# The first slot's low parts by VectorE from PSUM, and a new order for row numbers, tables and scales

## The edit

On TensorE the turning of slot 0's hidden values is done half by half, the first half between the 18th and the 19th matmul of `first_hidden`; the row-number lookup follows, then the second half, 20 matmuls of `first_results`, the turning of slot 1's rows, the last 4 matmuls, the first layer of slot 1, the turning of slot 2's rows, and only then the lookup of the scales. The low parts of slot 0's hidden values are subtracted by VectorE straight from PSUM (`low_first`), no longer by GpSimd from a copy of ScalarE's in SBUF, and that copy falls away. The same holds for the low parts of slot 2's rows. On VectorE the order is row numbers, tables, slot 1's low rows, scales; a second step of `tab_done` says that the scales are there.

```diff
--- before.py
+++ after.py
@@ -754,18 +754,19 @@
             pool.wait_ge(x2_stored, 16 * NT)
             pool.wait_ge(slot_done, 1)
             gather(1)
-            low_hidden(0)
             gather(2)
             pool.wait_ge(tab_done, 1)
             slots = pool.value_load(counts[0:1, 1:2], min_val=NT, max_val=SLOTS)
             gather(3)
 
             def slot_step(t):
-                if t < SLOTS - 1:
+                if 1 < t < SLOTS - 1:
                     low_rows(t + 1)
                 if t < SLOTS - 3:
                     gather(t + 3)
                 low_hidden(t)
+                if t == 1:
+                    pool.wait_ge(tab_done, 2)
                 scatter(t - 1)
 
             for t in range(1, NT):
@@ -1144,14 +1145,6 @@
             pe.matmul(ps[:, RANK_B[2], 0:E], upper[:, :], oh[:, NT - 1, :], start=False, stop=False)
             pe.matmul(ps[:, RANK_B[2], E:2 * E], ones[:, :], oh[:, NT - 1, :], start=False, stop=True)\
                 .then_inc(rank_done, 1)
-            first_hidden(11, FIRST_H)
-
-            pe.wait_ge(ohlo_done, len(ROUTES))
-            pe.wait_ge(sel_done, 1)
-            for t in range(NT):
-                mm = pe.matmul(ps[:, SLOT_B, 0:SCOLS], ohlo[:, t, :], sel_tok[:, t, :],
-                               start=(t == 0), stop=(t == NT - 1))
-            mm.then_inc(slots_done, 1)
             def turn_rows(t, r):
 
                 pe.wait_ge(xs_in[r], 16 * ((t - r) // 2 + r) if isinstance(t, int) else 8 * (t - r) + 16 * r)
@@ -1194,8 +1187,8 @@
                     products(ps[:, H_B + m, :], xsTh, xsTl, KT,
                              lambda c, low=0: part * W1_STRIDE + (W1P[0] // 4 + low + c * FE + m * BANK)).then_inc(h_done, 1)
 
-            def turn_hidden(t):
-                for m in range(HB):
+            def turn_hidden(t, halves=range(HB)):
+                for m in halves:
                     pe.wait_ge(h_relu, HB * t + m + 1)
                     need(pe, h_high, HB * (t - 1) + m + 1)
                     for c in range(BANK // P):
@@ -1226,22 +1219,30 @@
                     turn_rows(t + 1, r_next)
                 results(t - 1, between=lambda: turn_hidden(t))
 
-            turn_hidden(0)
+            first_hidden(11, 18)
+            turn_hidden(0, (0,))
+            first_hidden(18, FIRST_H)
+
+            pe.wait_ge(ohlo_done, len(ROUTES))
+            pe.wait_ge(sel_done, 1)
+            for t in range(NT):
+                mm = pe.matmul(ps[:, SLOT_B, 0:SCOLS], ohlo[:, t, :], sel_tok[:, t, :],
+                               start=(t == 0), stop=(t == NT - 1))
+            mm.then_inc(slots_done, 1)
+            turn_hidden(0, (1,))
+            first_results(0, 20)
+            turn_rows(1, 1)
+            first_results(20, FIRST_Y)
+            pe.wait_ge(tab_done, 1)
+            hidden(1)
+            turn_rows(2, 0)
+            slots = pe.value_load(counts[0:1, 1:2], min_val=NT, max_val=SLOTS)
+            last = pe.value_load(counts[0:1, 2:3], min_val=NT - 1, max_val=SLOTS - 1)
             pe.wait_ge(sel_done, 2)
             for t in range(NT):
                 mm = pe.matmul(ps[:, SCALE_B, 0:2 * SCOLS], ohlo[:, t, :],
                                sel[:, t, :, :].rearrange("p a s -> p (a s)"), start=(t == 0), stop=(t == NT - 1))
             mm.then_inc(slots_done, 1)
-
-            first_results(0, 10)
-            turn_rows(1, 1)
-            first_results(10, 16)
-            pe.wait_ge(tab_done, 1)
-            hidden(1)
-            turn_rows(2, 0)
-            slots = pe.value_load(counts[0:1, 1:2], min_val=NT, max_val=SLOTS)
-            last = pe.value_load(counts[0:1, 2:3], min_val=NT - 1, max_val=SLOTS - 1)
-            first_results(16, FIRST_Y)
             turn_hidden(1)
             with pe.Fori(1, NT // 2) as j:
                 slot_step(2 * j, 1)
@@ -1485,21 +1486,21 @@
                 copy_x2(t)
             copy_x2(NT - 1)
 
-            def relu(t):
+            def relu(t, halves=range(HB)):
                 first = isinstance(t, int) and t == 0
-                for m in range(HB):
+                for m in halves:
                     act.wait_ge(h_done, HB * t + m + 1)
                     need(act, h_turned, HB * (t - 1) + m + 1)
                     act.activation(hs[:, m * BANK:(m + 1) * BANK], ps[:, H_B + (HB - 1 - m if first else m), :],
                                    ACT.Relu).then_inc(h_relu, 1)
-                    if first and m == 0:
-                        exponents(1, TPB, NT)
 
             def copy_rows(t):
                 turned = ps[:, XS_B, :].rearrange("p (t n) -> p t n", n=P)
                 act.wait_ge(xs_turned, t + 1)
                 need(act, xs_split, t)
-                act.activation(xsraw[:, :, :], turned, ACT.Copy)
+
+                if not (isinstance(t, int) and t == 2):
+                    act.activation(xsraw[:, :, :], turned, ACT.Copy)
                 need(act, h_done, HB * t)
                 act.activation(xsTh[:, :, :], turned, ACT.Copy).then_inc(xs_high, 1)
 
@@ -1528,15 +1529,25 @@
                 copy_hidden(t, lambda: scale_out(t - 1, r_before))
 
             act.wait_ge(x2_stored, 16 * NT)
-            relu(0)
-            copy_hidden(0)
+            relu(0, (0,))
+            exponents(1, TPB, NT)
+            for m in range(HB):
+                if m > 0:
+                    relu(0, (m,))
+                act.wait_ge(h_turned, m + 1)
+                at = slice(m * FK // HB, (m + 1) * FK // HB)
+                act.activation(hsTh[:, at, :], ps[:, HT_B + m, :].rearrange("p (t n) -> p t n", n=P), ACT.Copy)\
+                   .then_inc(h_high, 1)
 
             act.wait_ge(xs_turned, 2)
             act.activation(xsTh[:, :, :], ps[:, XS_B, :].rearrange("p (t n) -> p t n", n=P), ACT.Copy)\
                .then_inc(xs_high, 1)
             act.wait_ge(tab_done, 1)
             slots = act.value_load(counts[0:1, 1:2], min_val=NT, max_val=SLOTS)
-            slot_step(1, 0)
+            relu(1)
+            copy_rows(2)
+            act.wait_ge(tab_done, 2)
+            copy_hidden(1, lambda: scale_out(0, 0))
             slot_step(2, 1)
             with act.Fori(1, NT // 2 - 1) as j:
                 slot_step(2 * j + 1, 0)
@@ -1930,28 +1941,25 @@
             dve.tensor_tensor(sel_tok[:, :, :], ohhi[:, :, :],
                               vals[:, :, 0].bitcast(F32).unsqueeze(2).to_broadcast([P, NT, SCOLS]), ALU.mult)\
                .then_inc(sel_done, 1)
-            after(scales(1, TPB, NT))
-            dve.tensor_tensor(sel[:, :, :, :], ohhi[:, :, :].unsqueeze(2).to_broadcast([P, NT, 2, SCOLS]),
-                              vals[:, :, 1:3].bitcast(F32).unsqueeze(3).to_broadcast([P, NT, 2, SCOLS]), ALU.mult)\
-               .then_inc(sel_done, 1)
+
+            def low_first(m):
+
+                at = slice(m * FK // HB, (m + 1) * FK // HB)
+                dve.wait_ge(h_high, m + 1)
+                dve.tensor_tensor(hsTl[:, at, :], ps[:, HT_B + m, :].rearrange("p (t n) -> p t n", n=P),
+                                  hsTh[:, at, :].bitcast(F32), ALU.subtract).then_inc(h_split, 1)
+
+            low_first(0)
             end_d = do(dve.tensor_tensor(endt[:, :], first[:, :], tiles[:, :], ALU.add))
             used_d = do(dve.tensor_scalar(used[:, :], tiles[:, :], 0.0, None, ALU.is_gt))
 
             dve.wait_ge(slots_done, 1)
             number = ps[:, SLOT_B, 0:SLOTS]
             dve.tensor_scalar(gidx[:, :], number, -1.0, 0.0, ALU.add, ALU.max).then_inc(slot_done, 1)
-            no_d = do(dve.tensor_scalar(nowhere[:, :], number, 0.0, float(2 * N), ALU.is_equal, ALU.mult))
-            dve.wait_ge(slots_done, 2)
-            sh_d = do(dve.tensor_copy(scale_h[:, :], ps[:, SCALE_B, 0:SLOTS]))
-            after(no_d)
-            do(dve.scalar_tensor_tensor(out=sidx[:, :], in0=number, scalar=-1.0, in1=nowhere[:, :],
-                                        op0=ALU.add, op1=ALU.add))
-            after(sh_d)
-            do(dve.tensor_tensor(slot[:, :], scale_h[:, :], ps[:, SCALE_B, SCOLS:SCOLS + SLOTS], ALU.add))
-
             after(end_d)
             past_d = do(dve.tensor_tensor(past[:, :, :], iota_slot[:, 0:SLOTS].unsqueeze(2).to_broadcast([P, SLOTS, E]),
                                           endt[:, :].unsqueeze(1).to_broadcast([P, SLOTS, E]), ALU.is_ge))
+            low_first(1)
             after(used_d)
             ub_d = do(dve.tensor_tensor(used_bef[:, :, :], used[:, :].unsqueeze(1).to_broadcast([P, E, E]),
                                         before[:, :, :], ALU.mult))
@@ -1993,9 +2001,27 @@
             dve.nop().then_inc(tab_done, 1)
 
 
-            dve.wait_ge(xs_high, 2)
-            dve.tensor_tensor(xsTl[:, :, :], ps[:, XS_B, :].rearrange("p (t n) -> p t n", n=P),
-                              xsTh[:, :, :].bitcast(F32), ALU.subtract).then_inc(xs_split, 1)
+            def low_rows(t):
+                dve.wait_ge(xs_high, t + 1)
```

(19 more changed lines are left out.)

## The program it belongs to

```python
def reference(**kwargs):
    ...
    attn_out = _attn_ref(**attn_kwargs)
    B, H, S, D = attn_out.shape
    x = np.ascontiguousarray(attn_out.transpose(0, 2, 1, 3)).reshape(B * S, H * D)
    x = _moe_ref(x=x, **moe_kwargs)          # dense gated layer, 512 -> 1536 -> 512
    return _moe2_ref(x=x, **moe2_kwargs)

def _moe2_ref(x, w_gate, w_output_gate, w1, w2) -> np.ndarray:
    ...
    for e in range(E):                       # E = 8, N = 1536, D = 512, F = 1024
        mask = e_idx == e
        if not mask.any():
            continue
        h = np.maximum(x[mask] @ w1[e], 0.0)
        ye = h @ w2[e]
        out[mask] = gate_w[mask, None] * eom[mask, e, None] * ye
    return out.astype(np.float32)
```

## Baseline

| what | value |
|---|---|
| median of 3 runs | 584.3 us (582.35 to 584.85) |
| the profiled execution's own time | 582.43 us |
| its span in the profile | 580.7 us |
| TensorE matmuls busy | 562.6 us (97%) |
| VectorE / ScalarE / GpSimd busy | 228.2 / 215.5 / 205.6 us |
| chain that ended last | TensorE 91%, VectorE 5%, issue 2% |

### Profiler output for the unedited kernel

The page is one execution under the profiler, slowest core; times in us unless marked ns, Lnnn a source line. Parts: engine busy times, 40 slices in busy tenths (PEclk is TensorE's granted clock), DMA queues, the critical chain, the costliest instruction groups (busy, mean ns, idle before and its releaser), DMA issues.

```text
span 580.7 us, 10001 instructions
## 1 busy us (share of the span) xinstructions
PE 562.6 (97%) x3654; PEld 493.3 (85%) x3655; DVE 228.2 (39%) x441; ACT 215.5 (37%) x401; POOL 205.6 (35%) x174
## 2 busy tenths in 40 slices
PE   8999999999999999999999999999899999999993
PEld 7578989899999888999999988887788888888873
DVE  3596465554447222214623241316767042500000
ACT  5486453454445111222222233240234344333430
POOL 4436243233565200021332307000346554644542
PEclk9999999999999999999999999999899999999998
DMA  9999942211542301012122024301177123211110
GB/s 209 208 215 226 198 103 56 56 38 37 182 120 63 91 36 37 19 41 69 43 86 72 2 73 163 109 18 37 36 255 250 58 77 121 73 54 36 43 51 19
DMA packets 86714, 53.44 MB, mean 92 GB/s; under 512 B 46479, under 2 KB 77199, under 8 KB 86672
## 3 DMA queue, kind: packets, MB, share of 16 engines
q1 hardware_dynamic: 84352, 45.52, 30.5%
q0 software_dynamic: 2320, 7.34, 3.9%
HBM read 46.56 MB, written 6.55 MB: 91 GB/s over the span
## 4 chain that ended last, share of the span: by engine, by line
PE 91%; DVE 5%; issue 2%; DMA 1%; ACT 1%; POOL 1%; SPq 0%; POOLq 0%; DVEq 0%
PE ps L900 12%; PE ps L902 12%; PE ps L901 11%; PE ps L1177 8%; PE ps L1179 8%; PE ps L1178 8%; PE ps L918 6%; PE ps L920 6%; PE ps L919 6%; PE ps L791 2%; PE ps L838 2%; PE ps L1203 2%; PE ps L946 2%; PE ps L814 2%; PE ps L1131 1%
## 5 line engine op out<-in xcount | busy, mean ns | idle before, releaser
L900 PE MATMUL ps<-xTh,wh 128*128 128x384 f32 x384 | 133.1, 347 | 0.0
L902 PE MATMUL ps<-xTh,wl 128*128 128x384 f32 x384 | 128.9, 336 | 0.0
L901 PE MATMUL ps<-xTl,wh 128*128 128x384 f32 x384 | 128.6, 335 | 0.0
L673 POOL TENSOR_TENSOR wl<-wraw,wh 128x1024 fp32r<-128x1024 f32 x24 | 58.9, 2454 | 176.8 <-ACT wh L1329 176.8
L900 PEld LDWEIGHTS ps<-xTh,wh 128*128 128x128 f32 x384 | 72.2, 188 | 2.1 <-issue 1.1
L901 PEld LDWEIGHTS ps<-xTl,wh 128*128 128x128 f32 x384 | 72.3, 188 | 0.1
L902 PEld LDWEIGHTS ps<-xTh,wl 128*128 128x128 f32 x384 | 72.1, 188 | 0.0
L1342 ACT ACTIVATE th<-ps 128x384 f32<-128x384 f32 x48 | 23.6, 491 | 112.4 <-PE ps L902 112.4
L918 PE MATMUL ps<-woh,ah 128*128 128x512 f32 x144 | 57.4, 398 | 0.6 <-DVE acts L1633 0.6
L1624 DVE SCALAR_TENSOR_TENSOR u<-th,ps 128x384 f32<-128x384 f32 x48 | 26.6, 553 | 76.5 <-ACT th L1342 76.5
L920 PE MATMUL ps<-woh,al 128*128 128x512 f32 x144 | 56.3, 391 | 0.0
(11 more groups left out here) (222 smaller groups left out, 915.3 us busy)
## 6 DMA issues: line engine op xcount, KB each, us to landing
staged<-in_moe_w SPq DMA_DIRECT2D x24, 512.0 KB, 4.1
wraw<-in_moe_w_gate SPq DMA_DIRECT2D x24, 256.0 KB, 3.0
wraw<-in_moe_w_val SPq DMA_DIRECT2D x24, 256.0 KB, 3.4
vw<-in_v SPq DMA_DIRECT2D x20, 192.0 KB, 5.2
kraw<-in_k SPq DMA_DIRECT2D x12, 256.0 KB, 4.8
qraw<-in_q SPq DMA_DIRECT2D x12, 256.0 KB, 5.1
vraw<-in_v SPq DMA_DIRECT2D x6, 512.0 KB, 6.5
woraw<-in_moe_w_out SPq DMA_DIRECT2D x12, 256.0 KB, 5.3
```

What stands on the lines that cost most here:

```text
L673: pool.tensor_tensor(wl[:, r, :, :], wraw[:, r, :, :], wh[:, r, :, :].bitcast(F32), ALU.subtract)\
L900: pe.matmul(o, wh[:, n % 2, part, col], xTh[b][:, t, tok], start=(t == 0), stop=False)
L901: pe.matmul(o, wh[:, n % 2, part, col], xTl[b][:, t, tok], start=False, stop=False)
L902: mm = pe.matmul(o, wl[:, n % 2, part, col], xTh[b][:, t, tok], start=False, stop=(t == KT - 1))
```

## Timing with the edit

Faster: a run takes 0.59% less time than it did.

The changed kernel took 580.27 us (median of 4 runs, 579.35 to 580.88) against 584.44 us (582.35 to 584.85): the ratio is 0.9941 with a 95% interval of 0.992 to 0.9963, which is 3.4 us (2.2 to 4.7) of 584.44. The medians themselves lie 4.2 us apart, the two profiled spans only 1.7 us (580.7 and 579.0). The stretch that the change touches is read best from slot 0's first matmul to slot 1's and slot 2's first matmul.

A forecast was written before the change was run, and what follows sets the result against it. TensorE was taken to bound the routed stage: 1.51 + 1.80 = 3.31 us gone, less 0.46 for a new wait, is 2.85 us off 584.3. Forecast 581.4 us, 8 times in 10 between 579.7 and 583.2.

The forecast's parts named there:

- The wait of 1.51 us between the layers: Between slot 0's two layers: TensorE's 1.51 us standing for GpSimd's low part was to go, with no idle time left.
- 1.80 us that the lower clock behind it cost: Slot 0's second layer: ten matmuls took 4.12 us where 2.32 would have done; this 1.80 us was to go.
- A new wait before slot 1: Four matmuls (0.93 us) cover 1.58 us of copy and subtraction: about 0.65 us idle where 0.19 was, 0.46 more.
- The way to end slower: Second low part's wait and new idle time each lower the clock, 1.80 us apiece: 585.1 us; chance of slower 0.07.
- The scales' lookup only moves: Its 1.50 us of TensorE moves to where slot 0's last eight matmuls stood (1.86 us), which now run earlier.
- Later slots keep their rhythm: Slots after the changed stretch keep their rhythm; no term in the sum.
- The change takes GpSimd out of this wait: Slot 0, between layers: first half's low part lies behind the row-number lookup, second half has 12 matmuls to hide in.
- All on the path that sets the end: The whole 2.85 us saved was said to lie on the path that sets the kernel's end.
- they should be ready: Before slot 1: VectorE's tables should be ready before the low rows' new wait ends; no size given.

## Review

### Why the prediction was right

The forecast was 581.4 us (579.7 to 583.2), faster by about half a per cent; 580.27 us was measured, 0.59% less with an interval of 0.37 to 0.8%, which doesn't settle whether it is more than the half per cent. The main cause, as forecast: TensorE no longer stands 1.51 us for GpSimd's low part between slot 0's two layers, and the second layer runs at the full clock. From slot 0's first matmul to slot 2's (the stretch below) the kernel before took 28.09 us and the changed one 24.98, 3.11 us less.

- The wait of 1.51 us between the layers, and 1.80 us that the lower clock behind it cost, were to go. Right: no idle time is left there, and 20 matmuls of the second layer take 4.57 us at a granted clock of 1.00, where ten had taken 4.12 us at 0.58.
- A new wait before slot 1 was to cost 0.46 us more than the old one there. Right to the hundredth: 0.65 us of idle time was forecast, for the four matmuls that are left to cover the 1.58 us of copying and subtracting, and 0.65 us was measured. The way to end slower, that this idle time and one for the second low part would each bring the clock down (585.1 us), did not come true: there is no idle time for the low part, and the clock stayed at 1.00.
- The scales' lookup only moves. Right: nothing waits for it in its new place, and it takes 1.25 us on the chain. Later slots keep their rhythm. Right too: from slot 2's first matmul to the last second layer the kernels took 137.04 and 137.30 us.
- These terms add up to 2.85 us, against 3.11. About 0.18 us of the rest is a gap before the row-number lookup (in the kernel before the last matmul of the first layer is issued at 409.49 us and the lookup starts at 409.90, where neighbours are 0.23 us apart); turning the first half ahead of it shifted that lookup behind its input.
- "The change takes GpSimd out of this wait". True, but not what the gain hangs on. With the new order and GpSimd's low parts put back the kernel took 580.25 us (stretch 25.10 us). With VectorE's low parts alone, in the old order, the stretch shrank by 2.28 of the 3.11 us (25.81; 581.95 us): the wait was gone, but TensorE stood 0.17 us for the gather of slot 1's rows, 0.60 before slot 1 for VectorE's tables, and 0.20 before slot 2 for GpSimd's low rows. Both parts take the same wait away; they don't add.
- "All on the path that sets the end" was the step that was too easy. With the old wait filled by idle matmuls the clock stayed at 1.00, and the time did not move (583.19 us, ratio 1.0004, 0.9989 to 1.002): 1.23 us of new idle time came before slot 1 and 0.81 before slot 2. VectorE's tables were the next limit, since their first operation (`past`) lasted 2.45 us beside GpSimd's subtractions and 0.32 without; slot 1 can't start before TensorE has read its table entries, and here it started 2.04 us after the last table operation had begun. With the tables ahead of the scales as well, slot 1 started 1.58 us earlier than in the kernel before; with the tables moved alone it did not start earlier at all. So the clock's 1.80 us were worth their price because the change also ended the tables earlier, at 415.48 us in place of 418.81, and gave slot 2's low rows to VectorE. The prediction said of the tables that they should be ready, without a row for it; slot 2's low rows, for which the old order made TensorE stand 0.07 to 0.66 us in three traces, it did not name.

VectorE's 2.45 us in `past` fit what the Trainium skill says in "SBUF — State Buffer", under "Who interferes with whom": a VectorE instruction with two inputs in SBUF and a GpSimd instruction that reads SBUF can't run together, and the second to issue blocks until the first has ended. The trace agrees: `past` has two SBUF inputs, began 0.26 us after the first of GpSimd's two subtractions had begun and ended at 416.37 us, 0.19 after the second had ended.

That the medians lie 4.2 us apart and not 3.1 has to do with the end, and with luck. The last second layer follows about 2 us of idle time, and it took 5.37 us in some profiles and 6.94 in others, where the clock fell. Of the changed kernel's four runs two have a mean granted clock of 0.994 (580.75 and 580.88 us) and two of 0.996 and 0.997 (579.8 and 579.35); in the traces the first goes with one fall of the clock and the others with none. Of the kernel before, three of four took 584.3 to 584.85 us. Their clocks are not on record, but in its other series runs with a clock of 0.990 or 0.991 took 583.16 to 585.64 us and runs with 0.992 to 0.994 took 582.18 to 583.77, so probably most of these had the fall at the end as well. With the idle time at the end filled in both kernels they lie 3.56 us apart, near the 3.43 us between the stretches of those two runs; the intervals of the two ratios leave more than 1 us on either side.

### What to carry to other kernels

When a wait of the bounding engine is to be removed, ask what is next in line: here the tables, a gather's landing and the next slot's low rows each stood within about 1 us behind it, and the clock's gain became real only where these moved too. Splitting a stage in halves and putting independent work between them can hide a slow helper as well as a faster one; try the order before moving the work. An idle stretch of TensorE can cost more than its length in the work behind it, but the clock's share is a gain only where no other wait takes it up.

### What the runs showed of the hardware

After an idle time of 1.51 us TensorE's granted clock fell to its lower level, 1.2 of 2.4 GHz: in the kernel before, and again in the run with the tables moved alone, ten matmuls behind it took about 4 us. After 12 to 26 matmuls of 128 columns on the identity in the same place it stayed at 1.00. It also stayed there after idle times of 0.65 us (the changed kernel) and 1.23 us (the kernel before with that wait filled) before slot 1. Before the last layer it fell after idle times of 1.85, 1.86 and 2.19 us in three traces and did not after 1.68 to 2.16 us in five others, so the length alone doesn't decide.

GpSimd and VectorE held each other up in both directions: a 128x64 operation of VectorE's tables took 3.1 us beside GpSimd's two subtractions (0.21 alone), and GpSimd's subtraction of 512 columns took 1.27 us in one profile and 2.01 us in another, where a subtraction of expert weights by VectorE was under way when it began.

From the start of VectorE's last table operation to slot 1's first matmul passed 2.02 and 2.04 us in the two traces in which TensorE waited for nothing else; two reads of table entries, 0.3 to 0.5 us each, lie in that time.
